# A grouped convolution and a rational feed-forward layer: first convolution ahead of the second taps, first group by bank, half of w_in's low parts by DMA

## The edit

- w_in's pieces are requested ahead of the second tile's taps and x; the second tile's softmax stands behind the first convolution instead of ahead of it, and the third tile's softmax ends inside tile 0.
- In group 0 of tile 0, ScalarE and VectorE work bank by bank (512 columns) instead of on 1536, and VectorE instead of a DMA adds beta to den.
- The low parts of pieces 2 and 3 no longer go through TensorE and PSUM: ScalarE writes minus wi_hi into den, a DMA adds it onto the staged w_in, and GpSimd copies the sum to wi_lo.
- VectorE makes two of the seven products of the second convolution (3 steps), GpSimd the other 10 steps, spread over groups 0 to 3 of tile 0. The convolutions after it catch up over five tiles with more steps early in each.
- In tiles 0 to 4 both transposes of the next tile are made late in the tile (group 4 or 5, the second one behind group 5's products), where before, from tile 1 on, the first stood at group 1. Later tiles keep the old places.

```diff
-FIRST_XT1 = 5
+FIRST_XT0, LATE_XT1 = 5, 5
+LATE_TILES = 5
+DVE_ADDS = (0,)
...
-        HANDED_OVER = 5
+        HANDED_OVER = 2
...
+        CONV1_STEPS_OF = (3, 3, 3, 1, 0, 0)
+        def late(t):
+            return isinstance(t, int) and t < LATE_TILES
+        STEPS_OF = ((0, 0, 0, 2, 2, 3), (3, 3, 3, 2, 2, 2), (3, 3, 3, 2, 2, 2), (3, 3, 2, 2, 2, 2),
+                    (3, 3, 2, 2, 2, 2), (3, 2, 2, 2, 2, 2))
+        SPILLED = len(STEPS_OF) - 1
...
             load_x(0, 0)
-            load_taps(1, 1)
             load_wi(0)
             load_wi(1)
-            load_x(1, 1)
             load_wi(2)
             load_wi(3)
+            load_taps(1, 1)
+            load_x(1, 1)
...
+            def conv1_step(n):
+                if n == 0:
+                    pool.wait_ge(conv_by_dve, CONV_STEPS + DVE_STEPS1)
+                conv_step(n + DVE_STEPS1, 1, -DVE_STEPS1, from_step=DVE_STEPS1)
+            for piece in range(EARLY_PIECES, PIECES):
+                pool.wait_ge(minus_hi_ready, piece - EARLY_PIECES + 1)
+                pool.dma_start(wi_stage(piece), minus_hi(piece),
+                               accum_op=ALU.add).then_inc(wi_lo_by_dma[piece - EARLY_PIECES], 16)
+            def late_lo_piece(piece):
+                units = slice(piece * PIECE, (piece + 1) * PIECE)
+                pool.wait_ge(wi_lo_by_dma[piece - EARLY_PIECES], 16)
+                pool.tensor_copy(wi_lo[:, :, units], wi_stage(piece)).then_inc(late_lo_ready, 1)
+            late_lo_piece(EARLY_PIECES)
             pool.wait_ge(coef_ready, 1)
...
+                    if first:
+                        for n in range(sum(CONV1_STEPS_OF[:q]), sum(CONV1_STEPS_OF[:q + 1])):
+                            conv1_step(n)
                     if first and q == 0:
-                        finish_conv1()
+                        late_lo_piece(PIECES - 1)
...
+                    for n in range(STEPS_OF[plan][q]):
+                        ahead = 2 + at // CONV_STEPS
+                        step = at % CONV_STEPS
+                        parity = (odd + ahead) % 2
+                        at += 1
+                        if not conv_ahead and ahead == 2:
+                            continue
+                        if step == 0:
...
+                        conv_step(step, parity, conv_done(t + ahead - 1))
+                    if taps_ahead and q == (3 if first else 2):
+                        pool.wait_ge(conv_steps, conv_done(t + 1))
                         pool.wait_ge(max_ready, t + 1)
                         pool.tensor_tensor(per_head(taps[1 - odd]), raw_heads(taps_raw[1 - odd]),
...
+                    act.wait_ge(wi_hi_ready, piece + 1)
+                    act.activation(minus_hi(piece), wi_hi[:, :, units].bitcast(F32), ACT.Copy,
+                                   scale=-1.0).then_inc(minus_hi_ready, 1)
...
             wi_hi_piece(0)
             wi_hi_piece(1)
+            wi_hi_piece(2)
             wi_lo_piece(0)
-            wi_hi_piece(2)
+            wi_hi_piece(3)
             wi_lo_piece(1)
             hi_part1(0, 0, hps[:, BANK1, :])
             hi_part0(0, 0)
-            wi_hi_piece(3)
...
+            def first_group():
+                act.wait_ge(root_ready, 1)
+                for n in range(GROUP_CHUNKS[0]):
+                    cols = slice(n * COLS, (n + 1) * COLS)
+                    end = n + 1 == GROUP_CHUNKS[0]
+                    act.wait_ge(h_ready if end else first_h, 1 if end else n + 1)
+                    absolute = act.activation(slot(den, 0)[:, cols], h_of(0)[:, cols], ACT.Abs, scale=absb[:, 0:1])
+                    square = act.activation(slot(beta, 0)[:, cols], h_of(0)[:, cols], ACT.Square,
+                                            scale=root[:, 2:3])
+                    if end:
+                        absolute.then_inc(abs_ready, 1)
+                        square.then_inc(square_ready, 1)
+                    act.activation(slot(num, 0)[:, cols], h_of(0)[:, cols], ACT.Identity, scale=coef[:, 3:4],
+                                   bias=coef[:, 2:3]).then_inc(lin_ready if end else first_lin, 1)
...
+                    if xt_ahead and not late(t) and q == XT0:
                         hi_part0(t + 1, 1 - odd)
-                    if xt_ahead and q == XT1 and not first:
+                    if xt_ahead and not late(t) and q == XT1:
                         hi_part1(t + 1, 1 - odd, hps[:, BANK1, :])
-                    if first and q == FIRST_XT1:
+                    if xt_ahead and late(t) and q == LATE_XT1:
                         hi_part1(t + 1, 1 - odd, hps[:, BANK0, :])
+                    if first and q == 0:
+                        first_group()
+                        continue
+                    if first and q == 2:
+                        act.wait_ge(late_lo_ready, PIECES - EARLY_PIECES)
                     if not first or q >= RING:
...
             pre_softmax_start(0, 0)
             pre_softmax_end(0, 0)
-            pre_softmax_start(1, 1)
...
             dve.tensor_scalar(root[:, 2:3], root[:, 2:3], 0.5, None, ALU.mult).then_inc(root_ready, 1)
-            pre_softmax_start(2, 0)
+            pre_softmax_start(1, 1)
             lo_part1(0, 0, hps[:, BANK1, :])
             lo_part0(0, 0)
+            pre_softmax_end(1, 1)
             pre_conv(1, HANDED_OVER)
-            pre_softmax_end(2, 0)
...
+            def dve_add(t, odd, q):
+                g = place(odd, q)
+                dve.wait_ge(square_ready, DMA_GROUPS.index(q) + 1)
+                dve.tensor_tensor(slot(den, g), slot(den, g), slot(beta, g), ALU.add).then_inc(first_q, 1)
+            def first_num():
+                for n in range(GROUP_CHUNKS[0]):
+                    cols = slice(n * COLS, (n + 1) * COLS)
+                    end = n + 1 == GROUP_CHUNKS[0]
+                    dve.wait_ge(lin_ready if end else first_lin, 1 if end else n + 1)
+                    dve.tensor_tensor(slot(num, 0)[:, cols], slot(num, 0)[:, cols], h_of(0)[:, cols],
+                                      ALU.mult).then_inc(num2_ready if end else first_num2, 1)
+                    dve.wait_ge(num2_ready if end else first_num2, 1 if end else n + 1)
+                    passed = dve.scalar_tensor_tensor(slot(num, 0)[:, cols], slot(num, 0)[:, cols], coef[:, 1:2],
+                                                      h_of(0)[:, cols], ALU.add, ALU.mult)
+                passed.then_inc(h_used, 1)
...
-                    if first and n == 0:
-                        pe.wait_ge(wi_lo_ready, 2 * PIECES if q > 2 else 2 * LAST_PIECE[q] + 2)
+                    if first and n == 0 and LAST_PIECE[q] < EARLY_PIECES:
+                        pe.wait_ge(wi_lo_ready, 2 * LAST_PIECE[q] + 2)
+                    if first and n == 0 and LAST_PIECE[q] >= EARLY_PIECES:
+                        pe.wait_ge(late_lo_ready, LAST_PIECE[q] - EARLY_PIECES + 1)
...
+                        if not first and late(t - 1) and q == 0 and n == 0 and m == 3:
+                            pe.wait_ge(xt_lo_ready, 2 * t + 2)
...
                 last.then_inc(h_ready, 1)
...
+            def conv_there(t):
+                pe.wait_ge(conv_steps, conv_done(t + 1))
+                pe.sem_inc(pe_passed, 1)
...
-                    pe.wait_ge(xt_lo_ready, 2 * t + 2)
+                    pe.wait_ge(xt_lo_ready, 2 * t + (1 if late(t - 1) else 2))
                 for q in range(GROUPS):
                     i = GROUPS * t + q
+                    if xt_ahead and first and q == FIRST_XT0:
+                        conv_there(t)
+                        transpose0(1 - odd)
                     if not first or q >= 2:
                         pe.wait_ge(h_used, i - 1)
-                    if xt_ahead and q == (XT0 if first else XT1):
-                        pe.wait_ge(conv_steps, conv_done(t + 1))
-                        pe.sem_inc(pe_passed, 1)
-                    if xt_ahead and q == XT1 and not first:
+                    if xt_ahead and not first and q == XT0:
+                        if late(t):
+                            conv_there(t)
+                        transpose0(1 - odd)
+                    if xt_ahead and not late(t) and q == XT1:
+                        conv_there(t)
                         transpose1(1 - odd, hps[:, BANK1, :])
-                    if xt_ahead and not first and q == XT1 + 2:
+                    if xt_ahead and not late(t) and q == XT1 + 2:
                         pe.wait_ge(xt_lo_ready, 2 * t + 3)
-                    if xt_ahead and q == XT0:
-                        transpose0(1 - odd)
-                    if first and q == FIRST_XT1:
+                    first_product(t, q, odd, first)
+                    if xt_ahead and late(t) and q == LATE_XT1:
                         pe.wait_ge(xt_lo_ready, 2 * t + 3)
                         transpose1(1 - odd, hps[:, BANK0, :])
-                    first_product(q, odd, first)
-                    if first and q == 1:
```

(43 more changed lines are left out.)

108 lines of the change are left out of this document (61 added, 47 removed).

## What the kernel has to compute

```
# x (4, 4096, 192), weight_gen (4, 4096, 8 heads, 7 taps), w_in (192, 2048), w_out (2048, 192)
w = softmax(weight_gen, axis=-1)                      # with 1e-9 in the denominator
x_pad = concatenate([zeros((B, 6, D)), x], axis=1)    # causal window of 7 tokens
y = einsum('bshk,bskhg->bshg', w, windows of x_pad)   # (16384, 192)
h = y @ w_in
P = a[0] + a[1] * h + a[2] * h**2 + a[3] * h**3
Q = 1.0 + abs(b[0]) * abs(h) + abs(b[1]) * h**2
out = (P / (Q + 1e-06)) @ w_out
```

## Baseline

| what | value |
|---|---|
| time, median of 3 (lowest to highest) | 1334.13 us (1332.96 to 1334.41) |
| time of the profiled execution | 1334.01 us |
| span of the profiled execution | 1332.2 us |
| TensorE (PE) busy | 1305.5 us, 98% |
| ScalarE (ACT) busy | 1266.6 us, 95% |
| VectorE (DVE) busy | 1188.6 us, 89% |
| GpSimd (POOL) busy | 1057.3 us, 79% |

### One profiled run, no edit

One profiled execution on the slowest core, in us unless ns is written; L12 is line 12 of the kernel. 1 busy time (PEld: TensorE's weight loads), 2 busy tenths in 40 slices (PEclk: granted clock), 3 DMA queues, 4 the chain that ended last, 5 costly groups with the idle time before them and its releaser, 6 DMA issues.

```text
span 1332.2 us, 19099 instructions
## 1 busy us (share of the span) xinstructions
PE 1305.5 (98%) x6880; PEld 1174.5 (88%) x6880; DVE 1188.6 (89%) x868; ACT 1266.6 (95%) x1074; POOL 1057.3 (79%) x684
## 2 busy tenths in 40 slices
PE   5899999999999999999999999999999999999998
PEld 3688899999999999999999999999999999999998
DVE  8888898898898898898998898898898898898886
ACT  4889999999999999999999999999999999999997
POOL 0988788888888888888888888888888888888422
PEclk9999999999999999999999999999999999999999
DMA  6444544545545545545545545545545446435332
GB/s 216 105 107 111 137 89 116 136 100 119 134 89 119 130 100 124 129 89 123 127 99 129 124 89 127 122 100 133 119 89 133 116 100 139 110 85 106 83 74 69
DMA packets 35710, 151.45 MB, mean 114 GB/s; under 512 B 3952, under 2 KB 10352, under 8 KB 35696
## 3 DMA queue, kind: packets, MB, share of 16 engines
q0 software_dynamic: 18288, 99.88, 37.8%
q1 hardware_dynamic: 17120, 51.39, 11.5%
q10 hardware_dynamic: 288, 0.00, 0.0%
HBM read 38.80 MB, written 12.58 MB: 39 GB/s over the span
## 4 chain that ended last, share of the span: by engine, by line
PE 89%; ACT 4%; DMA 2%; DVE 2%; POOL 1%; issue 1%; SPq 0%; POOLq 0%; ACTq 0%; DVEq 0%
PE ops L785 46%; PE hps L775 42%; DMA den<-beta 2%; PE hps L751 1%; ACT beta L564 1%; ACT den L561 1%; ACT num L567 1%; ACT den L533 1%; PE hps L758 1%; DMA taps_raw<-in_weight_gen 0%; DVE num L708 0%; DVE gate L632 0%; DVE acc L643 0%; ACT den L536 0%; PE ops L858 0%
## 5 line engine op out<-in xcount | busy, mean ns | idle before, releaser
L785 PE MATMUL ops<-wo,gate 128*128 128x192 f32 x4072 | 692.8, 326 | 3.1 <-ACT out_sb L527 1.9
L785 PEld LDWEIGHTS ops<-wo,gate 128*128 128x128 f32 x4072 | 671.3, 190 | 20.6 <-issue 2.7
L708 DVE TENSOR_TENSOR num<-num,hps 128x1536 f32<-128x1536 f32 (+1 forms) x192 | 301.7, 1571 | 116.4 <-ACT num L567 115.4
L692 DVE SCALAR_TENSOR_TENSOR gate<-num,coef,den 128x1536 f32<-128x1536 f32 x191 | 398.5, 2086 | 2.0 <-ACT den L536 1.0
L370 POOL TENSOR_TENSOR acc<-acc,prod 128x768 f32<-128x768 f32 x150 | 326.1, 2174 | 11.7
L367 POOL TENSOR_TENSOR prod<-xwin,taps 128x768 f32<-128x768 f32 x180 | 325.4, 1808 | 2.5
L711 DVE SCALAR_TENSOR_TENSOR num<-num,coef,hps 128x1536 f32<-128x1536 f32 (+1 forms) x192 | 314.3, 1637 | 6.8
L567 ACT ACTIVATE num<-hps,coef 128x1536 f32<-128x1536 f32 (+1 forms) x192 | 287.4, 1497 | 0.0
L533 ACT ACTIVATE den<-den 128x1536 f32<-128x1536 f32 x191 | 258.5, 1354 | 7.2 <-DMA den<-beta 7.2
L405 POOL DMA_DIRECT2D den<-beta x127 | 111.9, 881 | 192.6 <-ACT beta L564 176.8
L536 ACT ACTIVATE den<-den 128x1536 f32<-128x1536 f32 x191 | 257.3, 1347 | 5.1
(11 more groups left out here) (66 smaller groups left out, 814.8 us busy)
## 6 DMA issues: line engine op xcount, KB each, us to landing
den<-beta POOLq DMA_DIRECT2D x127, 768.0 KB, 5.8
xwin<-in_x_windows SPq DMA_DIRECT2D x32, 960.0 KB, 4.7
out<-out_sb SPq DMA_DIRECT2D x31, 384.0 KB, 5.6
taps_raw<-in_weight_gen SPq DMA_DIRECT2D x32, 112.0 KB, 5.2
num<-in_w_in SPq DMA_DIRECT2D x4, 512.0 KB, 8.8
wo<-in_w_out SPq DMA_DIRECT2D x1, 1536.0 KB, 12.2
out<-out_sb SPq DMA_DIRECT2D x2, 192.0 KB, 1.9
coef<-in_a ACTq DMA_DIRECT2D x1, 2.0 KB, 3.2
```

The source lines that it names most:

```text
L692: dve.scalar_tensor_tensor(slot(gate, g), slot(num, g), coef[:, 0:1], slot(den, g), ALU.add, ALU.mult).then_inc(gate_ready, 1)
L708: dve.tensor_tensor(slot(num, g), slot(num, g), h_of(q), ALU.mult).then_inc(num2_ready, 1)
L785: last = pe.matmul(ops[:, j // 2, (j % 2) * D:(j % 2 + 1) * D], gate[:, g % GATE_RING, n * COLS + j * P:n * COLS + (j + 1) * P], wo[:, c, ...
```

## Measured

The edit cost 0.82% of the run time.

The changed kernel takes 1344.66 us (median of 4, 1344.15 to 1345.51) against 1333.89 us for the kernel before beside it: ratio 1.0082, 95% interval 1.0065 to 1.0100, so it is slower by 10.8 us.

The account below looks back on a forecast made before the run. TensorE, busy 98% of the span, was taken to bound the kernel. Gains of 2 and 8.1 us less 1.5 us gave 8.6 us, so 1334.1 would become about 1325.5 us, range 1319 to 1331.5.

Parts of the forecast that it names:

- I charge 1.5 us: Tiles 0 to 3: loss charged for GpSimd's later second convolution, which group 5 of tile 0 could want earlier, and later waits.
- late transposes give GpSimd time to catch up: After the second convolution's handover: later transposes let GpSimd recover, with nothing changed from tile 5 on; no size given.
- the premise that TensorE, busy 98% of the span, bounds the kernel: Whole kernel: only TensorE time given back at the start counts, and all later tiles follow it.
- the forecast 48 to 50: Tile 0: GpSimd, handed the second convolution near 25 us, finishes it near 48 to 50 us rather than 41.
- 2 + 8.1: Start and tile 0: 2 us from an earlier first convolution, 8.1 us of low-part work and waiting leaving TensorE.
- ScalarE's first logarithm: Tile 0, group 0: expected near 33 us instead of 40.49, the same gain seen from ScalarE, not a second one.
- the later tiles are unchanged: From tile 5 on: nothing changes.
- the way to slower: Tiles 1 to 4: GpSimd late, transposes leave no cover, 3 to 4 us each, 1338 us; slower given 0.07.

## Review

### Why the prediction was wrong

The forecast was a gain of 8.6 us: 2 us from an earlier start, 8.1 us from low-part work taken off TensorE, less 1.5 us for GpSimd's extra load and later waits. The kernel became 10.8 us slower.

**The step that failed is "I charge 1.5 us" for GpSimd's extra load and later waits, with "late transposes give GpSimd time to catch up".** At group 4 of tile 0, the fifth of its six groups, the changed kernel was 5.7 us ahead of the kernel before (46.45 against 52.17 us). From there on it lost 17.2 us, where 1.5 were charged: 9.2 in the rest of tile 0, 3.3 in tile 1, 5.4 in tiles 3 to 5, less 0.7 in tile 2 (in the profiled executions, whose spans differ by 11.5 us). Behind it stands the premise that TensorE, busy 98% of the span, bounds the kernel, so that what it is given back at the start is kept by all later tiles. It was not kept: the next tile's halves come through GpSimd, ScalarE and VectorE, and these were late.

**The main cause** is GpSimd's one queue, together with late transposes that left TensorE no work to cover a wait.

- Tile 0: with ten steps of the second convolution instead of four, GpSimd finished it at 53.7 us, not the forecast 48 to 50. A subtraction behind it held ScalarE for 5.0 us. Out of that VectorE's low halves came late, and TensorE stood 6.8 us in front of the second transpose.
- Tile 1: an addition by DMA was issued from GpSimd's queue 4.6 us after its data were ready, behind steps of a convolution and a subtraction. ScalarE stood 7.1 us for it and TensorE then 4.3 us.
- Tiles 3 to 5: they took 125.8 instead of 120.4 us. In tile 2 an addition by DMA was again issued 4.6 us late, ScalarE came late to the last halves of tile 3, and TensorE waited 1.25 us for them and 1.20 us more behind that; its waits in these tiles come to 3.8 of the 5.4 us.

How much each is worth, the runs show in part. With nearly all of GpSimd's work on the second and third convolution left out, the changed kernel gained 8.4 us and the kernel before 4.9: this load costs the change about 3.5 of its 10.8 us. Of the other 7.2 us, 5.7 lie in tiles 3 to 5. These tiles were settled (120.4 us) when the late transposes of tiles 1 to 4 and the extra GpSimd steps with which those tiles catch up were both taken out, in a kernel that became 6.6 us faster by it. The two weren't taken out one by one. Late transposes alone, on the kernel before and with its GpSimd plan, cost 3.5 us (ratio 1.0024, 1.0014 to 1.0034), but there tile 3 took 40.3 us and not 43.1, and TensorE didn't wait for the last halves. So the cost in tiles 3 to 5 belongs to the pair; how it is shared is open. The remaining 1.5 us or so, ahead of tile 3, has no name.

**"2 + 8.1" for an earlier start and for low parts taken off TensorE** was nearly there where it was counted, and was not free. Group 2 of tile 0 started 7.8 us earlier (31.64 against 39.40 us), 1.1 of it from the start. But that needed VectorE to hand its share of the second convolution to GpSimd. In the kernel before, the product behind the low parts, at 39.40 us, could not have started before VectorE released group 0's bank at 39.13 us. With only the earlier start and the low parts by DMA, VectorE's work as before, TensorE stood 10.4 us waiting for VectorE, tile 0 took the same 45.7 us, and the kernel took 1335.4 us against 1334.1 beside it. With five of the seven products given back to VectorE in the changed kernel, TensorE waited 8.6 us for VectorE in front of group 2, which started at 37.54 us, and the kernel was 2.0 us slower. So the 8.1 us and GpSimd's load were one trade, and the prediction booked them as two terms. By itself the low parts' new way costs 1.3 to 3.1 us, by three comparisons, and the earlier start alone is worth nothing at the end: ratio 0.9999 (0.9990 to 1.0008).

**ScalarE's first logarithm**, forecast near 33 us, came at 35.37: it waited 2.1 us for VectorE's addition, which replaced the DMA's.

**Right** was that the later tiles are unchanged (from tile 9 on to 0.1 us; tile 5 is still 0.4 us longer), and that the way to slower would be GpSimd late with its convolutions and late transposes leaving nothing to cover a wait. That is what happened; it was given 7% and 1338 us, with 3 to 4 us in each of four tiles, where tile 0 alone lost 9.2 us from its group 4 on.

**Not the cause, or for at most some 2 us:** TensorE's granted clock. It was lower in the changed kernel (0.74 in 56 to 72 us and 0.79 in 104 to 120 us, between its levels of 1.2 and 2.4 GHz, around waits of 6.8 us and 4.3 us). With filler work that kept it at 0.90 and 1.00 in those stretches the kernel took 1344.9 us, the same. The filler ran some 1.8 us past the first wait, and that may hide a gain of as much.

**Open** is also what group 0 by bank gives or costs by itself. Putting it back gave 1.0 us, in a kernel in which TensorE waits about 7 us in tile 1 for GpSimd's next convolution, so the number is only a hint. No version was found that beats the kernel before: the best, with the early start and the third tile's softmax behind group 0, took 1332.66 us, ratio 0.9997 (0.9988 to 1.0006).

### What to carry to other kernels

An engine that is busy 98% of the span need not be what paces the start-up: before counting work taken off it, look at what the next instruction behind that work needs (here a release by VectorE, 0.3 us before it started). Being ahead in the middle of a tile isn't being ahead at its end: this kernel was 5.7 us ahead at the fifth of six groups and 3.5 us behind at the start of the next tile. When two or three in-order queues are all late, moving work between them moves the wait; relieving one of them by leaving work out shows how much it holds. And a plan by which a late engine catches up over several tiles has a price in those tiles (here, with the late transposes that went with it, 5.4 us in tiles 3 to 5), which a sum over the first tile doesn't show.

### What the runs showed of the hardware

VectorE and GpSimd slowed each other. In the run with the convolution halves made in parallel, two additions of 128x768 on VectorE took 4.00 us while GpSimd made two products in 4.46 us:

```profile
30.11 4.00 DVE L681 TENSOR_TENSOR acc<-acc,gate 128x768 f32<-128x768 f32 x2
31.06 4.46 POOL L405 TENSOR_TENSOR prod<-xwin,taps 128x768 f32<-128x768 f32 x2
```

In the kernel before, with GpSimd idle, two such additions took 1.94 us:

```profile
30.49 1.94 DVE L643 TENSOR_TENSOR acc<-acc,gate 128x768 f32<-128x768 f32 x2
```

From 30.11 to 35.52 us the four took 5.4 us, about the sum of what they take alone (1.94 and twice 1.81 us, an estimate from these rows and the mean of GpSimd's products), as if they had gone one after another. VectorE's operation on PSUM wasn't slowed: its product with three banks of hps took 1.74 us beside GpSimd's work in both kernels, and 1.76 us at the end of the kernel before, with GpSimd idle. The Trainium skill, "SBUF — State Buffer", section "SBUF: two separate sides", says that a VectorE operation with two SBUF inputs and a GpSimd operation share a port pair that one holds for a whole instruction; these rows agree. It may be a reason why splitting a convolution over both engines gave nothing here; no run shows that apart.

A DMA issued from GpSimd's queue waits for the compute ahead of it there. The same add-DMA of tile 2 went out 4.6 us after its data were ready in the changed kernel (146.57 and 151.14 us), behind convolution steps and a subtraction, and 0.6 us after them in the kernel before with late transposes alone (144.00 and 144.58 us), where GpSimd had no step in between.

In tiles 0 and 1 of the changed kernel TensorE's granted clock fell to 0.50 (1.2 GHz) behind or within waits of 2.22 us (from 54 us on), 6.78 us (64 to 66 us) and 4.27 us (112 us). It didn't fall behind waits of 2.58 and 2.72 us at 31.64 and 38.13 us. The filler work that raised it again changed no end time, within the 2 us said above. That a visibly lower clock can cost so little was not expected.
